# First two row tiles loaded from SyncE's queue between the two weight halves of the first expert, and the last result tile stored from SyncE's queue

**Profiler page.** How to read it: one execution, slowest core, us unless ns; L and a number is a source line. 1 busy time by engine, 2 the same in 40 slices (tenths; PEclk the granted TensorE clock), 3 DMA queues, 4 the chain that set the end, 5 groups by cost and what they waited for, 6 DMA issues and landing times.

```text
span 547.4 us, 13591 instructions
## 1 busy us (share of the span) xinstructions
PE 459.6 (84%) x5212; PEld 421.2 (77%) x5212; DVE 401.6 (73%) x682; ACT 283.0 (52%) x461; POOL 80.1 (15%) x118
## 2 busy tenths in 40 slices
PE   5724987877799961399999999999986899998997
PEld 5524876766688951288989999898985889997996
DVE  5998799767844375479999999999961569667574
ACT  4312242322333431389989898999950354344343
POOL 3202550401100214101010110101003400000000
PEclk9755877677767775599999999999999799999899
DMA  7570318969980106537645764741002400000202
GB/s 128 109 144 3 60 33 299 331 212 381 402 329 4 61 26 210 169 119 273 220 171 197 259 184 158 255 150 43 29 26 67 124 0 1 2 1 1 86 1 87
DMA packets 73172, 73.30 MB, mean 134 GB/s; under 512 B 41219, under 2 KB 66691, under 8 KB 73126
## 3 DMA queue, kind: packets, MB, share of 16 engines
q1 hardware_dynamic: 53302, 37.64, 23.5%
q10 hardware_dynamic: 15856, 22.81, 11.3%
q0 software_dynamic: 3968, 12.19, 6.7%
HBM read 76.16 MB, written 31.06 MB: 196 GB/s over the span
## 4 chain that ended last, share of the span: by engine, by line
PE 50%; DVE 3%; ACT 2%; issue 1%; DMA 1%; POOL 1%; POOLq 0%; DVEq 0%; ACTq 0%
PE ps L1662 5%; PE ps L1664 5%; PE ps L1663 5%; PE ps L1645 5%; PE ps L1647 5%; PE ps L1646 5%; PE ps L1922 3%; PE ps L1920 3%; PE ps L1921 3%; PE ps L1933 3%; PE ps L1654 3%; PE ps L1934 3%; PE ps L1935 3%; PE ps L1635 1%; PE ps L1900 1%
## 5 line engine op out<-in xcount | busy, mean ns | idle before, releaser
L1603 DVE TENSOR_TENSOR w2l<-raw,w2h 128x768 fp32r<-128x768 f32 x76 | 67.7, 953 | 6.7 <-ACT w2h L1546 6.7
L1603 DVE TENSOR_TENSOR w1l<-raw,w1h 128x1024 fp32r<-128x1024 f32 x54 | 62.9, 1220 | 3.2 <-ACT w1h L1546 1.1
L1546 ACT CAST w2h<-raw 128x768 fp32r<-128x768 f32 x76 | 58.1, 851 | 0.2 <-DMA raw<-in_moe_w_dram 0.2
L1662 PE MATMUL ps<-w2h,hh 128*128 128x384 f32 x152 | 52.4, 345 | 1.8 <-DVE hl L1608 1.8
L1546 ACT CAST w1h<-raw 128x1024 fp32r<-128x1024 f32 x54 | 53.5, 1067 | 0.8 <-DMA raw<-in_moe_w_dram 0.8
L1664 PE MATMUL ps<-w2h,hl 128*128 128x384 f32 x152 | 51.0, 336 | 0.0
L1663 PE MATMUL ps<-w2l,hh 128*128 128x384 f32 x152 | 51.0, 335 | 0.0
L1645 PE MATMUL ps<-w1h,xh 128*128 128x512 f32 x114 | 47.4, 416 | 1.5 <-DVE xl L1595 1.5
L1647 PE MATMUL ps<-w1h,xl 128*128 128x512 f32 x114 | 45.4, 398 | 0.0
L1646 PE MATMUL ps<-w1l,xh 128*128 128x512 f32 x114 | 45.1, 395 | 0.0
L1783 ACT ACTIVATE h<-ps 128x384 f32<-128x384 f32 x32 | 15.6, 492 | 53.7 <-PE ps L1922 53.7
(11 more groups left out here) (250 smaller groups left out, 1075.6 us busy)
## 6 DMA issues: line engine op xcount, KB each, us to landing
raw<-in_moe_w_dram SPq DMA_DIRECT2D x57, 512.0 KB
raw<-in_moe_w_dram SPq DMA_DIRECT2D x76, 384.0 KB
x_sorted<-zeros ACTq DMA_DIRECT2D x5, 4416.0 KB, 19.5
x_all<-x_sorted POOLq DMA_DIRECT2D x19, 192.0 KB, 2.7
x_sorted<-x_all POOLq DMA_DIRECT2D x19, 192.0 KB, 2.2
q_nat<-in_q_dram SPq DMA_DIRECT2D x24, 96.0 KB, 3.1
v_nat<-in_v_dram SPq DMA_DIRECT2D x24, 96.0 KB, 3.1
out_dram<-res SPq DMA_DIRECT2D x12, 192.0 KB, 1.9
```

The source lines that it names most:

```text
L1546: act.copy(hi(par), raw).then_inc(s_wh, 1)
L1603: dve.tensor_tensor(lo(par), raw, hi(par).bitcast(F32), ALU.subtract).then_inc(s_wl, 1)
L1662: pe.matmul(psY[par], hh[:, i, c], w2h[:, par, f], start=(f == 0), stop=False)
```

**Old kernel.**

| what | value |
|---|---|
| time, median of 3 runs | 546.51 us (546.47 to 547.95) |
| profiled execution: its own time / its span | 549.02 / 547.4 us |
| busy PE, DVE, ACT, POOL | 459.6, 401.6, 283.0, 80.1 us |
| PE's share of the chain that ended last | 50% (the largest) |
| mean granted TensorE clock | 0.862 of full |
| granted clock from 210 to 232 us, from 232 to 234, from 234 to 240 | 0.50, 0.81, 1.00 |
| router's end and first expert tile | about 202 to 240 us |
| expert tiles | about 226 to 415 us |
| gathers of the gated convolution | 418.3 to about 433 us |

**Task.**

```python
for b in range(B):                       # B = 2, S = 768, D = 384, E = 8, F = 1024
    prev_e = -1
    for s in range(S):
        fresh_e = int(np.argmax(logits[b, s]))
        if s == 0 or local_gate[b, s] < 0.5:
            e = fresh_e
        else:
            e = prev_e if prev_e >= 0 else fresh_e
        prev_e = e
        p = softmax(logits[b, s])
        h = np.maximum(x[b, s] @ w1[e], 0.0)
        out[b, s] = p[e] * (h @ w2[e])
# third layer: h = relu(x @ w_in); c = conv over 3 neighbouring steps of h; out = (h * sigmoid(c)) @ w_out
```

**Change tried.** The rows of the first two tiles are loaded by SyncE with semaphores of their own (`s_x1`), after the three parts of w1 and before the four of w2; SyncE now does the waiting for the scatters. GpSimd ends the router's block with its scatters. The last tile's result is stored by SyncE with a semaphore of its own (`s_ylast`), its address read ahead of the wait for the result. Counts of the old semaphores are lowered to match. Hunks that only pass the new semaphores on are left out.

```diff
--- before.py
+++ after.py
@@ -96,6 +96,8 @@
             raw1 = middle.enter_context(nc.sbuf_tensor("raw1", [P, CD, F], F32))
             raw2 = middle.enter_context(nc.sbuf_tensor("raw2", [P, CF, DM], F32))
             s_xs = [sem(f"s_xs{i}") for i in range(2)]
+            s_x1 = [sem(f"s_x1{i}") for i in range(2)]
+            s_ylast = sem("s_ylast")
             front = attention(nc, q, k, v, beta, w_gate, w_local, w_in, w_out, wst, wst_room, raw1, raw2, wih, wil, woh, wol, s_wd, s_gh, s_gl,
                       ps, ident, x_all, wg, lg, tables, pos_i, x_sorted, s_zero, sem,
                       B, H, S, D, E, NSTEP, NG, U, NT, NTX, DM, CD)
...
@@ -1317,22 +1319,26 @@
         def _(sp):
             sp.wait_ge(s_t, TILE_E)
             e0 = sp.value_load(tile_e[0:1, 0:1], min_val=0, max_val=E - 1)
-            for k in range(NC):
+            for k in range(CD):
                 dst, src = weight_load(k, e0)
                 sp.dma_start(dst, src).then_inc(s_raw[k], 16)
 
+            sp.wait_ge(s_t, TILE_ROW)
+            rows = [sp.value_load(tile_row[0:1, j:j + 1], min_val=0, max_val=x_sorted.shape[0] - P) for j in range(2)]
+            front.scattered(sp, 2)
+            groups.scattered(sp, 1)
+            for j in range(2):
+                sp.dma_start(x_all[:, j], x_sorted[bass.ds(rows[j], P), :]).then_inc(s_x1[j], 16)
+
+            for k in range(CD, NC):
+                dst, src = weight_load(k, e0)
+                sp.dma_start(dst, src).then_inc(s_raw[k], 16)
+
         @block.gpsimd
         def _(pool):
 
             front.scatter(pool, 1)
             groups.scatter(pool, G)
-            front.scattered(pool, 2)
-            groups.scattered(pool, 1)
-
-            pool.wait_ge(s_t, TILE_ROW)
-            for j in range(2):
-                row = pool.value_load(tile_row[0:1, j:j + 1], min_val=0, max_val=x_sorted.shape[0] - P)
-                pool.dma_start(x_all[:, j], x_sorted[bass.ds(row, P), :]).then_inc(s_xs[j], 16)
 
         @block.scalar
         def _(act):
...
@@ -1508,6 +1514,10 @@
             for c in W2C:
                 load(c, e, w2_split(NT - 2, c + 1), new)
 
+            row = sp.value_load(tile_row[0:1, NT - 1:NT], min_val=0, max_val=(NTX - 1) * P)
+            sp.wait_ge(s_y, NT)
+            sp.dma_start(y_sorted[bass.ds(row, P), :], y[:, (NT - 1) % 2]).then_inc(s_ylast, 16)
+
         def first_row(pool, j):
             return pool.value_load(tile_row[0:1, bass.ds(j, 1)], min_val=0, max_val=(NTX - 1) * P)
 
...
@@ -1530,7 +1540,7 @@
                 for i in range(2):
                     rows_in(m * 2 + (i + 1), 1 - i)
                     results_out(m * 2 + i, i)
-            for j in range(NT - 3, NT):
+            for j in range(NT - 3, NT - 1):
                 results_out(j, j % 2)
 
         @block.scalar
...
@@ -1629,8 +1639,8 @@
 
         @block.tensor
         def _(pe):
-            def rows(j, par, n16):
-                pe.wait_ge(s_xs[par], n16)
+            def rows(j, par, ready, n16):
+                pe.wait_ge(ready, n16)
                 for c in range(CD):
                     t = pe.transpose(psX[:, c * P:(c + 1) * P], xs[:, par, c * P:(c + 1) * P], ident[:])
                 t.then_inc(s_xt, 1)
...
@@ -1664,19 +1674,19 @@
                     m = pe.matmul(psY[par], hl[:, i, c], w2h[:, par, f], start=False, stop=(f == CF - 1))
                 m.then_inc(s_yp, 1)
 
-            rows(0, 0, 16)
+            rows(0, 0, s_x1[0], 16)
             up(0, 0, first=True)
-            rows(1, 1, 16)
+            rows(1, 1, s_x1[1], 16)
             turn(0)
             with pe.Fori(0, TURNS) as m:
                 for i in range(UN):
-                    j, par, n16 = m * UN + (i + 1), (i + 1) % 2, m * (8 * UN) + (16 * (i // 2) + 32)
+                    j, par, n16 = m * UN + (i + 1), (i + 1) % 2, m * (8 * UN) + (16 * (i // 2) + 16)
                     up(j, par)
-                    rows(j + 1, 1 - par, n16)
+                    rows(j + 1, 1 - par, s_xs[1 - par], n16)
                     down(j - 1, 1 - par)
                     turn(j)
             up(NT - 2, 1)
-            rows(NT - 1, 0, 16 * ((NT + 1) // 2))
+            rows(NT - 1, 0, s_xs[0], 16 * ((NT - 1) // 2))
             down(NT - 3, 0)
             turn(NT - 2)
             up(NT - 1, 0)
...
@@ -1762,8 +1772,9 @@
 
         @block.gpsimd
         def _(pool):
-            pool.wait_ge(s_yd[0], 16 * ((NT + 1) // 2))
-            pool.wait_ge(s_yd[1], 16 * (NT // 2))
+            pool.wait_ge(s_yd[0], 16 * (NT // 2))
+            pool.wait_ge(s_yd[1], 16 * ((NT - 1) // 2))
+            pool.wait_ge(s_ylast, 16)
             for n in range(NSTEP):
                 if n == CW_ROW:
                     pool.wait_ge(s_cc, 1)
```

More of the change, by code:

```diff
@@ L117, in build_program @@
             router(nc, raw1, w1h, w1l, weight_load, s_raw, s_wh, s_wl, x_sorted, ps, ident, x_all, lg,
-                   tables, front, s_xs, pos_i, prob, tile_e, tile_new, tile_row, sem, B, S, E, NSTEP, CD, NC, NT)
+                   tables, front, s_x1, pos_i, prob, tile_e, tile_new, tile_row, sem, B, S, E, NSTEP, CD, NC, NT)
             block = outer.enter_context(nc.Block())
-            experts(nc, block, weight_load, s_raw, s_wh, s_wl, raw1, raw2, w1h, w1l, x_sorted, y_sorted, ps, ident, x_all, tile_e, tile_new, tile_row, s_xs, NTX,
-                    s_y, s_yd, conv_w, cw_r, s_cw, sem, E, DM, F, CD, CF, FC2, NC, NT)
-        gated_conv(nc, block, wih, wil, woh, wol, y_sorted, out, ps, ident, x_all, pos_i, prob, cw_r, CW_ROW, s_cw, s_y, s_yd, sem,
+            experts(nc, block, weight_load, s_raw, s_wh, s_wl, raw1, raw2, w1h, w1l, x_sorted, y_sorted, ps, ident, x_all, tile_e, tile_new, tile_row, s_xs, s_x1, NTX,
+                    s_y, s_yd, s_ylast, conv_w, cw_r, s_cw, sem, E, DM, F, CD, CF, FC2, NC, NT)
+        gated_conv(nc, block, wih, wil, woh, wol, y_sorted, out, ps, ident, x_all, pos_i, prob, cw_r, CW_ROW, s_cw, s_y, s_yd, s_ylast, sem,
                    B, S, DM, F, CD, CF, NT, NSTEP, KW)
@@ L1269, in router @@
 def router(nc, raw1, w1h, w1l, weight_load, s_raw, s_wh, s_wl, x_sorted, ps, ident, x_all, lg,
-           c, front, s_xs, pos_i, prob, tile_e, tile_new, tile_row, sem, B, S, E, NSTEP, CD, NC, NT):
+           c, front, s_x1, pos_i, prob, tile_e, tile_new, tile_row, sem, B, S, E, NSTEP, CD, NC, NT):
     BE = B * E
@@ L1425, in _, with experts @@
                 dve.tensor_tensor(w1l[:, 0, k], raw1[:, k], w1h[:, 0, k].bitcast(F32), ALU.subtract).then_inc(s_wl, 1)
-def experts(nc, block, weight_load, s_raw, s_wh, s_wl, raw1, raw2, w1h, w1l, x_sorted, y_sorted, ps, ident, x_all, tile_e, tile_new, tile_row, s_xs, NTX,
-            s_y, s_yd, conv_w, cw_r, s_cw, sem, E, DM, F, CD, CF, FC2, NC, NT):
+def experts(nc, block, weight_load, s_raw, s_wh, s_wl, raw1, raw2, w1h, w1l, x_sorted, y_sorted, ps, ident, x_all, tile_e, tile_new, tile_row, s_xs, s_x1, NTX,
+            s_y, s_yd, s_ylast, conv_w, cw_r, s_cw, sem, E, DM, F, CD, CF, FC2, NC, NT):
     HF = F // 2
@@ L1685, in _, with gated_conv @@
             down(NT - 1, 0, last=True)
-def gated_conv(nc, block, wih, wil, woh, wol, y_sorted, out, ps, ident, x_all, pos_i, prob, cw_r, CW_ROW, s_cw, s_y, s_yd,
+def gated_conv(nc, block, wih, wil, woh, wol, y_sorted, out, ps, ident, x_all, pos_i, prob, cw_r, CW_ROW, s_cw, s_y, s_yd, s_ylast,
                sem, B, S, DM, F, CD, CF, NT, NSTEP, KW):
```

**After the run.** Change in run time: -0.62%.

The changed kernel took 545.06 us (median of 12 runs, 540.91 to 548.02). The kernel before, run alongside, had a median of 548.48 us; the ratio is 0.9938, 95% interval 0.9911 to 0.9965, so the change made the kernel faster by 0.6%.

What follows compares the result with a forecast made beforehand. TensorE idles at the router's end and the experts' end behind chains through GpSimd's DMAs, both on the path that sets the end. Gains of 2.5 and 1.2 make 3.7 us, 546.5 to 542.8 us, range 540.9 to 545.0.

Steps and rivals of the forecast that it cites:

- The router's end: From the router's end to TensorE's first transpose: the moved row loads bring it from 226.24 to about 223.7, 2.5 us gained.
- GpSimd's queue being emptied: Router's end: the 2.9 us between GpSimd's end and TensorE's start look like its queue being emptied of two row loads.
- the scatters land one to three us earlier when only w1 lies ahead of them: Router's end: with only w1 ahead instead of about 3 MB of weights, scatters land at about 218 to 220.
- the 7.56 us that GpSimd stood: Router's end: GpSimd waited 7.56 us for its scatters, which landed behind about 3 MB of weights.
- six SyncE issues: Router's end: two row loads and four w2 issues take 3.6 us, ending SyncE's part at about 222.5 to 223.5.
- leaving the block: Router's end: an estimated 0.5 us between SyncE's part and the first transpose.
- the forecast of 223.7 for the transpose: Start of the experts: TensorE's first transpose at about 223.7 instead of 226.24, 2.5 us gained.
- W2 asked for later costs nothing: First expert tile: w2 lands later but is not wanted before the hidden part, some ten us on.
- The store: Experts' end: SyncE has the address already, so the last result is in DRAM 1.1 to 1.4 us sooner.
- the gathers move with it: Experts' end: the twelve gathers, which pace what follows, move with the earlier last store; 1.2 us in the sum.
- The clock as the way to the other side: Shifted stages: granted clock changes at another moment, half-speed matmuls give back more than gained, 549 us; slower overall 0.05.
- The level of the range: Whole kernel: 546.5 to 542.8 us, range 540.9 to 545.0; chance of faster 0.81.

**Why the prediction was right on what kept the block, and wrong in two terms and its level.**

**The main cause of the gain.** The change took the loads of the first two tiles' rows off GpSimd. TensorE's first transpose came 11.69 us after SyncE's first issue of the expert's weights instead of 14.71: 3.0 us, most of the measured 3.4 us (0.62% of 548.48). Three things make it up. First, 1.4 us lie between the landing of the last scatter and the first row load: GpSimd issued that load 1.6 us after the landing (220.0, 221.60), SyncE 0.2 us after it (220.4, 220.66). SyncE had read both addresses ahead of its wait, while GpSimd read each one behind it; what the engine and what this order is worth was not separated. Second, 1.2 us lie between the first row load's issue and the transpose, because the kernel before could not leave the router's block until GpSimd's own row loads had landed. Third, the scatters landed 0.5 us sooner.

**What held the block.** In four kernels that load rows from GpSimd, the next block began 0.7 to 0.8 us after the landing of GpSimd's last load, wherever that fell: landed 225.5 and begun 226.20 in the kernel before; 230.75 and 231.47 with w2 issued ahead of those loads; 230.4 and 231.16 with a third, four times larger GpSimd load; 228.96 and 229.66 with only the store moved. With the rows loaded by SyncE after all the weights, the block was left at 226.01 while the rows were still landing until 228.1 and 228.9.

**The engine gives most, the order adds to it only with the engine.** Loading rows from SyncE behind all the weights gave 12.79 us to the first transpose, as the rows took 4.3 us to land behind w2. Holding w2 back while GpSimd still loaded the rows made it 17.42 us, 2.7 us worse than before, as w2 then ran ahead of GpSimd's loads and the last of those took 5.9 us to land instead of 2.7. Both together gave 11.7 us. The Trainium skill, "DMA: Bandwidth & Descriptors", section "Queues, rings and completion order", says that each DMA engine takes turns between the queues that have work for it. By that rule w2 on SyncE's queue slows GpSimd's loads, and the trace agrees (2.7 to 5.9 us).

**The router's end, forecast 2.5 us, measured 3.0; one of its steps failed.** The prediction read the 2.9 us between GpSimd's last issue and TensorE's start as GpSimd's queue being emptied; that was right. The step "the scatters land one to three us earlier when only w1 lies ahead of them" did not hold. The last scatter landed 8.0 us after the first weight issue in the kernels with w2 held back, and 8.1 to 8.5 us after it in the four with all seven parts ahead: 0.2 to 0.5 us. Of the 7.56 us that GpSimd stood, which the prediction took for a wait for the scatters, the last 1.6 us came after they had landed. These shrank to 0.2 us on SyncE, a term that the prediction did not have. Together the two gave 1.9 us, inside what had been forecast for the scatters alone; that was luck. Of the other terms, six SyncE issues were to take 3.6 us and took 3.0, 0.43 each for the rows and 0.52 for w2; leaving the block was put at 0.5 us and took 0.4. The sum also had a slip: scatters at 218 to 220 and 3.6 us of issues give 221.6 to 223.6, not 222.5 to 223.5, so the forecast of 223.7 for the transpose stood at the late end of its own terms.

**W2 asked for later costs nothing.** As forecast: ScalarE's casts of w2 had 0.2 us of waiting before the change and none after. The stretch from the first transpose to the last result was 187.83 us against 188.47, but that follows the clock. At an equal eight slow matmuls in the first tile it was 188.15 us with w2 held back and 188.09 with w2 ahead.

**The store, forecast 1.1 to 1.4 us, measured 0.6: this step failed too.** The data did land sooner by what was forecast, 2.08 us after the result was ready instead of 3.33. The step "the gathers move with it" did not hold: the first gather began 0.89 us after the landing instead of 0.26. The change had put the wait for SyncE's store behind two others; with that wait put first, the gather began 0.26 us after the landing again, and the way from the result to the first gather was 2.34 us instead of 2.97. Forecast and trace then agree (1.25 us). The time of so small a part can't be told from medians: with the store alone moved the ratio was 1.0035, interval 0.9990 to 1.0081.

**The clock as the way to the other side.** The forecast named the granted clock as the strongest risk. It did not turn the result. In the first tile TensorE left the half clock 3.1 us after its first wide matmul instead of 4.0, and the experts took 0.6 us less in these two profiles; that is chance, not the change. The Trainium skill, "TensorE: Matmul & The Clock Gate", section "Part 1: The HAM clock gate", says that the number of slow matmuls at a kernel's start differs from run to run of the same kernel. The traces agree, here at the start of the experts: with the same code up to there, seven matmuls of 512 columns were slow in the changed kernel, eight with the store put back and twelve with only the waits reordered (ten in the kernel before). In the 20 us of the gathers the granted clock was 0.83 before and after, but 0.74 in the six other kernels, and the stretch from the first gather to the end was 129.0 to 129.1 us in the first two and 129.5 to 130.7 in the others: up to 1.7 us that no part of the change explains, since 0.83 occurred with the whole change and with none of it, and 0.74 with the whole change and its waits reordered as well as with the store alone. Why the level differs is left open.

**The level of the range.** 542.8 us was worked out from a median of 546.51 us of only three runs, which lay within 1.5 us of each other. In 12 runs the same kernel had a median of 548.48 and runs beyond 551 us. The forecast as a ratio was 542.8 / 546.51 = 0.993, and 0.9938 (0.9911 to 0.9965) was measured; as a time it was 2.3 us low, of which 2.0 us are the level and 0.3 us the smaller gain. The time lay 0.06 us above the range, so either would have sufficed to bring it inside: a base of 548.48, or the 0.6 us that the store did not give. Much scatter lies in a stage that the change doesn't touch: over eight profiles the first weight issue stood between 208.68 and 215.36 us, with granted clocks between 50 and 100 us of the span from 0.60 to 0.77. A range of 4 us was too narrow for a kernel that moves by more than that ahead of the change.

**What to carry to other kernels.**

Where every engine must have left one block before the next begins, look for the engine whose own loads hold it there; here these were GpSimd's and not SyncE's. Moving the loads that the next stage needs to the queue that doesn't hold the exit paid 1.9 us by itself, and 3.0 us when they also stood ahead of a bulk transfer that nobody needed yet. Held back without that move, the same bulk transfer ran into the small loads and cost 2.7 us. An engine that stands idle ahead of a load need not be waiting for the data: compare the landing with the issue. When an engine has several waits ahead of an operation, try the one that will be met last in the first place; here it was worth 0.6 us. Judge a change of under 1% by the stretches that it touches, counted from an event just ahead of it, and take the range of the total time from the scatter of many runs.

**What was not expected of the hardware.**

- Leaving a block behind GpSimd's loads took 0.7 to 0.8 us after the last landed, four times out of four; behind SyncE's issues it took 0.4 us after the last issue, with most of 1.5 MB of w2 still under way (by then the DMA engines had moved 0.6 MB since w2's first issue, 241 GB/s over 2.47 us).
- GpSimd issued its first row load about 1.6 us after the last scatter had landed, in all four kernels where it loads them; SyncE, with the addresses read ahead, 0.15 to 0.25 us after it.
- GpSimd's first gather began 0.26 us after the store had landed when the blocking wait stood first of two or three, and about 0.9 us after it when it stood second or third.
- Two row loads cost SyncE 0.43 us each, GpSimd 1.18 each (start to start, 221.60 to 222.78), as GpSimd read each row's address in between.
